# Attention with two MLP layers on one core: GpSimd's work in another order, the marks placed in halves, and the first weight loads issued in later heads

### Which function is being tuned?

```python
# attention: 2 x 8 heads, 768 tokens, head size 64, 6 hash bits
q_bits = (np.einsum('bhsd,dk->bhsk', q, proj) > 0).astype(np.int64)
k_bits = (np.einsum('bhsd,dk->bhsk', k, proj) > 0).astype(np.int64)
mask = q_bucket[:, :, :, None] == k_bucket[:, :, None, :]
scores = np.where(mask, scale * np.matmul(q, k.transpose(0, 1, 3, 2)), -1e9)
attn = softmax(scores)                      # rows divided by (sum + 1e-09)
x = np.matmul(attn, v)                      # heads side by side: 1536 x 512
# first MLP, 512 -> 2048 -> 512
h = x @ w_in
x = (h * np.tanh(softplus(h))) @ w_out
# second MLP, 512 -> 1024 -> 512
h = x @ w_in2
solu = h * softmax(h)
out = (layernorm(solu) * g_ln) @ w_out2
```

### What was edited?

GpSimd's work per pair is put in another order: `finish_x` is cut into `scale_x` (stays where it was) and `split_x` (moved to the next head, between the split of v and `add_pv`), and `early_split` of a pair moves to the first head of the next pair, likewise between the split of v and `add_pv`. The marks are placed in two halves of the columns, the first of them at the end of the head before. The weight load of a pair moves from the pair's end to its second head, behind the store of the inverse sums. The first load of w_raw[0] thus moves from head 0 to head 1; the loads of the norm gain and of w_raw[1] move from head 0 to head 4.

```diff
--- before.py
+++ after.py
@@ -186,7 +186,7 @@
 
             LOAD = 16
 
-            PLACED_HI, PLACED_LO, MARKED = 4 * 16, 2 * 16, 2 * 16
+            PLACED_HI, PLACED_LO, MARKED = 4 * 16, 2 * 16, 4 * 16
 
         NL = NF - NEARLY
         with ExitStack() as one:
@@ -458,13 +458,15 @@
                     for to in (k_hl[0:DH, s], k_hm[0:DH, s]):
                         sp.dma_start(to.bitcast(F32), qk_hi[DH:P].bitcast(F32)).then_inc(s_dh, 16)
 
-                def place_marks(i, s):
+                def place_marks(i, s, half):
                     if not exists(i, NHEAD):
                         return
-                    sp.wait_ge(s_mk, 2 * (i + 1))
+                    sp.wait_ge(s_mk, 2 * i + half + 1)
                     upto(s_sc, sp, QT * (i - 1))
-                    sp.dma_start(q_lm[DH:P, s].bitcast(F32), marks[0:DH].bitcast(F32)).then_inc(s_md, 16)
-                    sp.dma_start(k_hm[DH:P, s].bitcast(F32), marks[DH:P].bitcast(F32)).then_inc(s_md, 16)
+                    cols = slice(HALF * half, HALF * half + HALF)
+                    for to, rows in ((q_lm, slice(0, DH)), (k_hm, slice(DH, P))):
+                        sp.dma_start(to[DH:P, s, cols].bitcast(F32),
+                                     marks[rows, cols].bitcast(F32)).then_inc(s_md, 16)
 
                 def spread_inverse(i, h):
 
@@ -509,21 +511,22 @@
                         i = 2 * t + h
                         before = i - 1
                         pair = t if h else t - 1
-                        place_marks(i + 1, 1 - h)
                         if i == 0:
-                            sp.dma_start(w_raw[:, 0, :], w1[0]).then_inc(wld[0], 16)
+                            place_marks(i + 1, 1 - h, 0)
+                        place_marks(i + 1, 1 - h, 1)
+                        spread_inverse(before, 1 - h)
+                        if h == 1 and exists(t, NEARLY + 1):
+                            upto(s_el, sp, t)
+                            sp.dma_start(w_raw[:, 0, :], w1[t]).then_inc(wld[0], 16)
+                        if i == 4:
                             sp.dma_start(g_sb[:], g_ln).then_inc(c_g, 16)
                             sp.dma_start(w_raw[:, 1, :], w1[NEARLY + 1]).then_inc(wld[1], 16)
-                        spread_inverse(before, 1 - h)
                         load_v(i + 3, 1 - h)
                         move_pv(before, 1 - h)
                         spread_inverse_2(before, 1 - h, pair)
                         place(i + 2, h)
                         load_qk(i + 4, h)
-                    if exists(t, NEARLY):
-                        sp.wait_ge(s_el, t + 1)
-                        sp.dma_start(w_raw[:, 0, :], w1[t + 1] if isinstance(t, int) else w1[
-                            bass.ds(t + 1, 1)].rearrange("a p n -> (a p) n")).then_inc(wld[0], 16)
+                        place_marks(i + 2, h, 0)
                 for t in range(NPAIR):
                     body(t)
                 spread_inverse(NHEAD - 1, 1)
@@ -557,6 +560,8 @@
 
                     if not exists(i, NHEAD):
                         return
+                    if i % 2 == 0:
+                        upto(s_add, pool, i - 3)
 
                     pool.wait_ge(ldq[s], LOAD * (head + s))
                     pool.wait_ge(s_bits, i)
@@ -574,11 +579,16 @@
                     pool.wait_ge(s_lo, min(i + 4, NHEAD))
                     upto(s_vl, pool, min(i + 3, NHEAD))
                     upto(s_add, pool, i)
+
+                    if i % 2:
+                        upto(s_el, pool, min((i + 1) // 2, NEARLY))
+                    else:
+                        upto(s_xl, pool, i // 2)
                     pool.wait_ge(s_sh[h], LOAD * (i // 2 + 1))
                     pool.wait_ge(s_pe, GROUPS * (i + 1))
                     nc.gpsimd.tensor_tensor(x_f32[mine], pv_sb[mine, h], moved[mine], ALU.add).then_inc(s_add, 1)
 
-                def finish_x(t):
+                def scale_x(t):
 
                     if not exists(t, NPAIR):
                         return
@@ -587,6 +597,11 @@
                     x = x_f32[:].rearrange("p (j n) -> p j n", j=QT)
                     nc.gpsimd.tensor_tensor(x, x, inv_all[:].rearrange("p (n j) -> p j n", j=QT),
                                             ALU.mult).then_inc(s_xm, 1)
+
+                def split_x(t):
+
+                    if not exists(t, NPAIR):
+                        return
                     pool.wait_ge(s_xm, t + 1)
                     nc.gpsimd.tensor_copy(x_of(x_hi, t), x_f32[:]).then_inc(s_xh, 1)
                     pool.wait_ge(s_xh, t + 1)
@@ -597,7 +612,6 @@
 
                     if not exists(f, NEARLY):
                         return
-                    pool.wait_ge(s_add, 2 * f + 1)
                     pool.wait_ge(wld[0], 16 * (f + 1))
                     nc.gpsimd.tensor_copy(early(we_hi, f), w_raw[:, 0, :]).then_inc(s_eh, 1)
                     pool.wait_ge(s_eh, f + 1)
@@ -618,11 +632,14 @@
                         i = 2 * t + h
                         split_qk(i + 2, h, t + 1)
                         split_v(i + 1, 1 - h, t + h)
+
+                        if h == 0:
+                            early_split(t - 1)
+                        else:
+                            split_x(t - 1)
                         add_pv(i - 1, 1 - h)
                         if h == 0:
-                            finish_x(t - 1)
-                        else:
-                            early_split(t)
+                            scale_x(t - 1)
                 for t in range(NPAIR):
                     body(t)
 
```

### What did one profiled run look like?

How to read it: one execution, slowest core, us unless ns; L and a number is a source line. 1 busy time by engine, 2 the same in 40 slices (tenths; PEclk the granted TensorE clock), 3 DMA queues, 4 the chain that set the end, 5 groups by cost and what they waited for, 6 DMA issues and landing times. The chain is left out here.

```text
span 650.9 us, 10497 instructions
## 1 busy us (share of the span) xinstructions
PE 632.0 (97%) x3428; PEld 546.5 (84%) x3428; DVE 456.4 (70%) x855; ACT 389.0 (60%) x716; POOL 191.6 (29%) x171
## 2 busy tenths in 40 slices
PE   8979999999999999999999999999999999999997
PEld 5879899888999998888888888888888878888885
DVE  4869888888888896888556555576666666565753
ACT  5758777777777795766445444465555345454552
POOL 4246766676566851000000000000000023332330
PEclk9989999999999999999999999999999999999999
DMA  7768686876878731232000000011110013324231
GB/s 207 205 153 220 153 216 173 185 189 158 217 172 217 162 82 50 64 130 65 1 1 0 1 0 2 0 49 49 48 50 32 1 39 75 89 74 74 72 82 48
DMA packets 49555, 61.95 MB, mean 95 GB/s; under 512 B 29552, under 2 KB 32112, under 8 KB 49520
## 3 DMA queue, kind: packets, MB, share of 16 engines
q1 hardware_dynamic: 26000, 55.58, 32.3%
q10 hardware_dynamic: 23520, 5.93, 4.4%
HBM read 25.40 MB, written 3.19 MB: 44 GB/s over the span
## 5 line engine op out<-in xcount | busy, mean ns | idle before, releaser
L743 DVE TENSOR_SCALAR_CACHE_REDUCE junk<-scores 128x768 bf16<-128x768 f32 x96 | 91.5, 953 | 16.6 <-PE scores L857 15.5
L749 DVE TENSOR_TENSOR pt_lo<-probs_t,pt_hi 128x512 fp32r<-128x512 f32 x144 | 95.8, 685 | 7.5 <-ACT pt_hi L656 6.1
L656 ACT ACTIVATE pt_hi<-probs_t 128x512 fp32r<-128x512 f32 x144 | 80.9, 596 | 25.6 <-PE probs_t L871 24.5
L996 ACT ACTIVATE u_sb<-h 128x512 f32<-128x512 f32 x48 | 28.7, 598 | 112.4 <-PE h L359 112.4
L1149 POOL TENSOR_TENSOR st<-st 128x1 f32<-128x1 f32 x12 | 10.7, 894 | 288.2 <-DVE st L1249 288.2
L649 ACT ACTIVATE probs<-scores,nmax 128x768 f32<-128x768 f32 x96 | 86.5, 901 | 10.6 <-DVE junk L743 8.5
L871 PE MATMUL probs_t<-id_sb,probs 128*128 128x128 f32 x576 | 79.8, 274 | 1.4 <-DVE pt_lo L749 0.7
L895 PE MATMUL pv_out<-pt_hi,v_hl 128*128 128x256 f32 x288 | 79.7, 306 | 0.0
L871 PEld LDWEIGHTS probs_t<-id_sb,probs 128*128 128x128 f32 x576 | 67.9, 140 | 7.2 <-issue 1.5
L895 PE MATMUL pv_out<-pt_lo,v_hl 128*128 128x256 f32 x288 | 73.1, 283 | 0.0
L856 PE MATMUL scores<-k_hl,q_hh 128*128 128x384 f32 x192 | 65.3, 340 | 2.5 <-DMA k_hm<-marks 0.8
(11 more groups left out here) (134 smaller groups left out, 1526.4 us busy)
## 6 DMA issues: line engine op xcount, KB each, us to landing
w_raw<-in_w SPq DMA_DIRECT2D x16, 512.0 KB, 4.0
qk_raw<-in_qk_t SPq DMA_DIRECT2D x15, 384.0 KB, 5.1
q_hh<-qk_hi SPq DMA_DIRECT2D x30, 192.0 KB, 3.9
w_raw<-in_w SPq DMA_DIRECT2D x16, 256.0 KB, 2.6
v_raw<-in_v SPq DMA_DIRECT2D x16, 192.0 KB, 2.7
q_lm<-qk_lo SPq DMA_DIRECT2D x16, 192.0 KB, 4.5
k_hl<-qk_lo SPq DMA_DIRECT2D x16, 192.0 KB, 4.8
moved<-pv_sb SPq DMA_DIRECT2D x16, 192.0 KB, 3.0
```

The lines of the kernel that those rows point to most:

```text
L656: nc.scalar.activation(blocks(pt_hi, jj, g), bankful(jj, g), ACT.Copy).then_inc(s_ph[b], 1)
L743: nc.vector.tensor_scalar(junk[:, j % 2], ps[j % 2][:, :, 0:HALF], -SCALE, None, ALU.mult, ALU.min, accum_out=nmax[:, j % 2:j % 2 + 1]).th ...
L749: nc.vector.tensor_tensor(blocks(pt_lo, jj, g), bankful(jj, g), blocks(pt_hi, jj, g), ALU.subtract).then_inc(s_pl[b], 1)
```

### How fast was the old version?

| | |
|---|---|
| time, median of 3 runs | 652.1 us |
| time of the profiled execution | 652.75 us |
| its span | 650.9 us |
| TensorE busy | 632.0 us (97%) |
| VectorE busy | 456.4 us (70%) |
| ScalarE busy | 389.0 us (60%) |
| GpSimd busy | 191.6 us (29%) |
| TensorE busy, 0 to 20 us | 17.11 of 20 us |
| TensorE busy, 20 to 40 us | 15.57 of 20 us |
| TensorE busy, 60 to 80 us | 18.73 of 20 us |
| TensorE busy, 280 to 300 us | 20.00 of 20 us |

### What did the forecast say?

TensorE was taken to bound the kernel, busy 632.0 of 650.9 us. From 652.1 us, 5.4 us for the first gap and clock and 2.4 us for the later heads gave 644.3 us, range 640 to 648.5 us.

### What happened to the run time?

Faster: a run takes 1.8% less time than it did.

The kernel after takes 640.93 us (median of 4 runs, 640.48 to 641.23) against 652.15 us before (now 4 runs); the ratio is 0.9823, with a 95% interval of 0.9808 to 0.9839. That is 11.2 us less. The profiled execution's span went from 650.9 to 639.0 us.

What follows compares the result with a forecast made beforehand.

Steps and rivals of the forecast that it cites:

- The first gap: Before head 3's hash matmuls: moving 1 MB of weights out of head 0 removes nearly all of TensorE's 3.6 us wait.
- the estimate of 4 us for the megabyte: In head 0: the weights ahead of the placed low parts of q and k are worth about 4 us of transfer.
- The clock: Behind the gap at head 3: 18 matmuls take 4.13 us at granted clock 0.74; about 1.8 us more come back.
- The two terms, forecast at 5.4 us: At head 3: the removed wait of 3.6 us and the regained clock of 1.8 us, together 5.4 us.
- The later heads: In the later heads: 2.4 of TensorE's 5.6 us in 7 waits for GpSimd's split of q and k are won.
- a ring of GpSimd, SyncE's queue and the landing: In the later heads, at the split at 82.88 us: this cycle of about 15 us stays, limiting the gain there.
- The extra mark transfers: On SyncE: the additional transfers for the marks lie off the path; no cost was put down.
- The way to the other side: Odd heads: weight load delays landings 1 us in seven pairs, first gap moves elsewhere; 7 us lost, 659 us; slower chance 0.05.

### Why the forecast came out right in sign and in the early heads, and too small in the later ones

The measured time is 640.93 us, 11.2 us less than before. **Two causes are shown. Moving the first two weight loads out of head 0 is worth 5.5 us: with them put back the kernel took 646.44 us. Taking the split of the output out of GpSimd's even heads is worth 4.2 us: with GpSimd's order put back it took 645.12 us, and with only that split moved 641.03 us.** Moved by itself on the kernel before, the first of these gave 4.2 us (648.29 against 652.52 us). The two add to 9.7 of the 11.2 us.

A third, smaller cause is seen in the traces and was not run by itself: the pair's weight load, which waits for GpSimd's early split, no longer stands ahead of the marks in SyncE's order. The block that was loaded at the end of a pair is now loaded in the second head of the next pair, where GpSimd's split of the block before has long ended. Before the change TensorE's weight loader idled 2.2 us ahead of the scores of heads 7, 9, 11 and 13; with that load moved it does not, even with GpSimd's order put back. This part is 1.2 us in the traces; by the times of the runs it could be as much as 3.2 us, as the kernel with everything but GpSimd's order took 645.12 us and the one with only the first loads moved 648.29 us; the three steps, 4.2, 3.2 and 4.2 us, then make up the whole. Which of the two figures is nearer is open.

- *The first gap (forecast 3.6 us of waiting).* TensorE waited 3.6 us at 36.3 us for the hash operands of head 3, because GpSimd could not split them before the low parts of head 2 had landed, and these stood in the DMA queue behind 1 MB of weights. Right. The placement issued at 27.45 us had landed only at 37.06 us, 9.6 us later; after the change, issued at 26.40 us, it had landed by 31.34 us, 4.9 us. About 1 us of the gain is the earlier issue and 4.7 us the shorter way through the queue; the estimate of 4 us for the megabyte was close. With one of the two loads put back the split began 3.7 us late, with both 6.3 us. In the traces 4.3 us were gained by the start of head 3's hash, a little more than the wait itself. The Trainium skill, on the page "DMA: Bandwidth & Descriptors", section "Queues, rings and completion order", states that each DMA engine takes the descriptors of a queue in ring order; by that rule a small urgent transfer waits for the large idle one issued just ahead of it, and the trace agrees, with 9.6 against 4.9 us.
- *The clock (forecast 1.8 us).* Behind the gap, from 39.87 to 42.95 us, the granted clock was 0.50, the lower of its two levels, 1.2 GHz, and 12 matmuls ran in that time; head 3's first hash matmul took 0.66 us where the same matmul at full clock takes 0.44 us. Right in kind and somewhat too large: half of those 3.1 us is 1.5 us, and between the hash of head 3 and that of head 4 the kernel after gained 1.4 us. With one of the two loads put back the gap was 1.6 us and the clock stayed at 1.00 in that stretch. The Trainium skill, "TensorE: Matmul & The Clock Gate", Part 1, says of this that "the default state is throttled, and activity releases the throttle"; the rows show the clock throttled after 3.6 and 4.4 us of idling at this place and not after 1.6 us. The two terms, forecast at 5.4 us, came to 5.6 us in the traces and 5.5 us in the run with the loads put back.
- *The later heads (forecast 2.4 us).* This is the step that failed, in size. The traces show 6.5 us after head 6, and the run with GpSimd's order put back 4.2 us (5.4 us of the 6.5 in its trace). Three things were wrong in it.

  First, it let one even head stand for many: the split at 82.88 us had waited 1.68 us for its transfer, and from this the forecast held that a ring of GpSimd, SyncE's queue and the landing, about 15 us long, would stay. But in that trace from 97.79 us on every second split (97.79, 128.38, 157.77, 187.29 and 216.96 us) starts with no wait for a transfer at all. There GpSimd's own work, with its wait for the moved half of the output, was the limit: 15.04 us from split to split in an even head with the old order put back, 13.94 us with the new. Nor was the ring 15 us long: without GpSimd's delay it closes in about 14 us.

  Second, it priced the waits by TensorE's matmul rows alone. From the hash of head 7 on these rows show 3.7 us of waiting for the split before the change; the rows of TensorE's weight loader show 5.5 us idle ahead of the hash and 2.2 us ahead of the scores, against 0.8 and 0.6 us (ahead of transposes) after. The difference, 6.3 us, is near the gain that the traces show there (6.5 us). Two more traces bear this out: with GpSimd's order put back the loader idles 4.8 us more than in the kernel after (6.2 against 1.4 us) and the stretch from the hash of head 6 to that of head 15 is 5.4 us longer; with only the output's split moved it idles 1.4 us more and the stretch is 1.3 us longer. Why the matmul rows show less was not tested.

  Third, it put nothing down for the marks behind the pair's weight load, and spoke of that load only as a risk.
- *The extra mark transfers (forecast: off the path).* Right. With the marks placed whole the kernel took 641.11 us, 0.2 us from the kernel after.
- *The way to the other side (the pair's weight load ahead of the placements costs a microsecond in every odd head, and the gap moves elsewhere).* It did not come, and moving that load was a gain. After the change TensorE's matmul rows show no wait for a split from head 7 on. It still waits 1.5 us for the split of head 5 and 0.7 us for that of head 6. The pair's weight load is not the reason at head 5: the placement that this split waits for is issued at 56.30 us, and no weight load between 31.33 and 60.71 us. With the marks placed whole only the wait at head 6 is there (0.7 us), with only the output's split moved neither. What sets these two is open.

So the total was forecast 3.4 us too high (644.3 against 640.93 us), nearly all of it from the later heads; the measured time lies near the low end of the range, 640 us. That the first two terms together fit so closely is in part luck: the one was 0.7 us too small by the starts of the hash, the other 0.4 us too large.

### What carries over to other kernels?

Where an engine's work repeats with a period, add up its work and its waits from one recurrence to the next, for each of the alternating heads by itself. A busy share of 29% said nothing here: GpSimd was idle most of the time, and still its even head took 1.1 us longer than it had to (15.04 against 13.94 us), because 3.7 us of its slack lay in front of the sum, where it was of no use, and 2.7 us of work that was not urgent lay behind it. Large loads that are not needed soon should be issued where no urgent placement follows in the same queue; one megabyte in the wrong head cost 5.5 us. A load that must wait for an engine also holds everything issued behind it on the same queue, as the marks here. And look at the weight loader's idle time as well as the matmuls' when a wait is to be priced.

### What did the runs show of the hardware that was not expected?

- A wait shows smaller in the matmul rows than in the weight loader's. From head 7 on, five waits for the split of 3.7 us in total stood in the matmul rows of the kernel before; the loader idled 5.5 us ahead of the hash and 2.2 us ahead of scores, 7.7 us in all. After the change it idled 1.4 us, and the stretch was 6.5 us shorter.
- The clock does not fall behind every gap. Behind 1.6 us of idling at head 3, and behind 1.5 us at head 5 of the kernel after, it stayed at 1.00. Behind 3.6 us it was 0.50 for 3.1 us, and behind 4.4 us it was 0.80 on average over 8 us that hold the end of the gap. In the profiled execution with one load back it fell behind a gap of only 2.2 us, before the hash of head 6: that matmul starts at 84.39 us, and from 86 to 88 us the granted clock is 0.50, with 8 matmuls in those 2 us. The stretch around it, which also holds a wait of 1.4 us that the clock came through at 1.00:

```profile
60.00:90.00 30.00, 26.31 (x181) 24.93 (x180) 21.76 (x44) 19.94 (x42) 17.91 (x15) 0.94 0.71 171
```
